# Linear attention and two MLPs: raw weights of the second network loaded in halves at other steps, an earlier v and weight block, the first k maxima as a tree

### Which function is being tuned?

```python
q_s = exp(q - max(q, axis=-1));  q_s = q_s / (sum(q_s, -1) + 1e-9)
k_s = exp(k - max(k, axis=2));   k_s = k_s / (sum(k_s, 2) + 1e-9)      # softmax along the sequence
kv = einsum('bhsd,bhse->bhde', k_s, v)
x = einsum('bhsd,bhde->bhse', q_s, kv)                                 # 8 batches, 8 heads, 576 rows, 64
x = x.transpose(0, 2, 1, 3).reshape(4608, 512)
h = x @ w_in                                                           # 512 x 2048
x = (maximum(h, 0) + alpha * minimum(h, 0)) @ w_out                    # 2048 x 512
h = x @ w_in2                                                          # 512 x 1024
solu = h * softmax(h);  ln = (solu - mean) / sqrt(var + 1e-6) * g_ln
out = ln @ w_out2                                                      # 1024 x 512
```

### What does the change do?

- The raw weights (`load_ws`) come in two halves each, at steps 14 and 15 of chunks 2, 4 and 5 (the first pair of halves stays at chunk 0, step 15), where they came whole at (2, 11), (4, 7) and (5, 7). Two piece slots, (2, 13) and (4, 13), are left free, and the pieces behind them move on.
- In chunk 0 the last part of the next v is issued at step 6, not 7, and the last block of `w_in` at step 10 ahead of the next q, not at step 11 behind it.
- For the first batch, k's maxima over four rows are taken by two elementwise maxima, not by one reduction; the maximum of q's rest stands ahead of the copy of `acols`.
- The last tile's second store is issued by ScalarE, not by SyncE.

```diff
+        ktops_ok = sem("ktops_ok")
...
         WS_AT = (1, 6, 10, 13)
         WS_W2, WS = 14, 14 + NF2
-        WS_LOADS = {(0, 15): 0, (2, 11): 1, (4, 7): 2, (5, 7): 3}
+        WS_FREE = ((2, 13), (4, 13))
+        WS_STEPS = {at: n for n, at in enumerate((c, f) for c in range(1, 7) for f in WS_AT if (c, f) not in WS_FREE)}
+        WS_LOADS = {(0, 15): (0, 2), (2, 14): (2, 3), (2, 15): (3, 4), (4, 14): (4, 5), (4, 15): (5, 6),
+                    (5, 14): (6, 7), (5, 15): (7, 8)}
...
-                self.wait_in = 16 * (NF // 4) + (32 if self.first else 16)
+                self.wait_in = 16 * (NF // 4) + 32
...
-            if c > 0 and f in WS_AT and 4 * (c - 1) + WS_AT.index(f) < WS:
-                return Piece(4 * (c - 1) + WS_AT.index(f))
-            return None
+            return Piece(WS_STEPS[c, f]) if (c, f) in WS_STEPS else None
...
-            def load_ws(n):
+            def load_ws(n, half):
+
                 if n == 0:
                     sp.wait_ge(w_lo, NF)
-                else:
-                    sp.wait_ge(ws_lo, (7, WS_W2, WS_W2 + 4)[n - 1])
+                elif n < 3:
+                    sp.wait_ge(ws_lo, (7, WS_W2)[n - 1])
+                else:
+                    sp.wait_ge(ws_lo, WS_W2 + 2 + 2 * half)
                 if n < 2:
-                    for half in range(2):
-                        row = (2 * half + n) * P
-                        sp.dma_start(wst[:, 2 * half:2 * half + 2, :].rearrange("p a n -> p (a n)"),
-                                     w_in2[row:row + P, :]).then_inc(ws_in[n], 16)
-                else:
-                    row = 4 * (n - 2) * P
-                    sp.dma_start(wst[:, :, :], w_out2[row:row + 4 * P, :].rearrange("(a p) n -> p a n", p=P)
-                                 ).then_inc(ws_in[n], 16)
+                    row = (2 * half + n) * P
+                    sp.dma_start(wst[:, 2 * half:2 * half + 2, :].rearrange("p a n -> p (a n)"),
+                                 w_in2[row:row + P, :]).then_inc(ws_in[n], 16)
+                else:
+                    row = (4 * (n - 2) + 2 * half) * P
+                    sp.dma_start(wst[:, 2 * half:2 * half + 2, :],
+                                 w_out2[row:row + 2 * P, :].rearrange("(a p) n -> p a n", p=P)).then_inc(ws_in[n], 16)
...
-                    if c == 0 and f + 4 < NF:
+                    if c == 0 and f + 4 < NF - 1:
                         load_w(f + 4)
                     if f > 0:
                         store_g(c, f - 1)
-                    if c == 0 and 3 <= f <= 7:
+                    if c == 0 and 3 <= f <= 6:
                         load_v_part(1, f - 3)
+                    if c == 0 and f == 6:
+                        load_v_part(1, TT)
...
                         store_qz(b, 1)
+                        if c == 0:
+                            load_w(NF - 1)
                         if b + 1 < B:
                             load_q(b + 1)
...
                     if (c, f) in WS_LOADS:
-                        load_ws(WS_LOADS[c, f])
+                        for part in range(*WS_LOADS[c, f]):
+                            load_ws(part // 2, part % 2)
...
-                    for i in range(2):
+                    for i in range(1 if 2 * n + t == TILES - 1 else 2):
...
+            act.wait_ge(o_ok, TILES)
+            act.dma_start(out[B * S - REM:B * S, :], ost[REM:P, 1, :]).then_inc(o_st[1], 16)
...
+                part = main(K[b % 2])[:, n * HH:(n + 1) * HH, :, :]
+                if b == 0:
+                    tops = kmt[:, :].rearrange("p (h t d) -> p h t d", h=HH, t=2)
+                    if n == 1:
+                        dve.wait_ge(kmain_ok, 1)
+                    nc.vector.tensor_tensor(tops, part[:, :, 0:2, :], part[:, :, 2:4, :], ALU.max).then_inc(ktops_ok, 1)
+                    dve.wait_ge(ktops_ok, n + 1)
+                    nc.vector.tensor_tensor(kmax[:, n * HH * D:(n + 1) * HH * D].rearrange("p (h d) -> p h d", h=HH),
+                                            tops[:, :, 0, :], tops[:, :, 1, :], ALU.max).then_inc(kmain_ok, 1)
+                    return
...
             k_max(0)
+            q_max(0, 0)
             dve.wait_ge(at_done, 1)
             nc.vector.tensor_copy(acols[:, :], ps_h[:, 1, 0:NF + NF2]).then_inc(acols_ok, 1)
             dve.wait_ge(acols_ok, 1)
             nc.vector.tensor_scalar(nslope[:, :], slope, -1.0, 1.0, ALU.mult, ALU.add).then_inc(acols_ok, 1)
-            q_max(0, 0)
```

More of the change, by code:

```diff
@@ L1298, in k_main @@
                     dve.wait_ge(kt_done, min(b, 2))
+                part = main(K[b % 2])[:, n * HH:(n + 1) * HH, :, :]
[8 more added lines that the diff above has]
+                    return
                 nc.vector.tensor_reduce(kmax[:, n * HH * D:(n + 1) * HH * D].rearrange("p (h d) -> p h d", h=HH),
-                                        main(K[b % 2])[:, n * HH:(n + 1) * HH, :, :].rearrange("p h t d -> p h d t"),
+                                        part.rearrange("p h t d -> p h d t"),
                                         AX_X, ALU.max).then_inc(kmain_ok, 1)
```

### What did one profiled run look like?

The page is one execution under the profiler, slowest core; times in us unless marked ns, Lnnn a source line. Parts: engine busy times, 40 slices in busy tenths (PEclk is TensorE's granted clock), DMA queues, the critical chain, the costliest instruction groups (busy, mean ns, idle before and its releaser), DMA issues.

```text
span 1207.1 us, 16162 instructions
## 1 busy us (share of the span) xinstructions
PE 1187.6 (98%) x6013; PEld 982.4 (81%) x6013; DVE 891.2 (74%) x1165; ACT 538.2 (45%) x744; POOL 309.1 (26%) x233
## 2 busy tenths in 40 slices
PE   7999999999999999999999999999999999999998
PEld 6878887887888888888888888898788888888886
DVE  7768777786775475977769777686898787878772
ACT  4534534434354344443444344443556464545452
POOL 5722414132242000000000000036544535353310
PEclk8999999999999999999999999999999999999999
DMA  9998877869874735264270542498346545454444
GB/s 231 255 259 260 244 254 217 271 202 273 270 237 166 266 133 191 96 205 144 83 239 28 189 159 70 142 290 266 122 149 192 176 134 174 136 177 130 145 153 129
DMA packets 211918, 225.07 MB, mean 186 GB/s; under 512 B 63208, under 2 KB 148224, under 8 KB 211712
## 3 DMA queue, kind: packets, MB, share of 16 engines
q1 hardware_dynamic: 206064, 212.50, 56.4%
q0 software_dynamic: 5728, 11.53, 3.3%
q10 hardware_dynamic: 48, 0.01, 0.0%
HBM read 128.51 MB, written 95.48 MB: 186 GB/s over the span
## 4 chain that ended last, share of the span: by engine, by line
PE 83%; DVE 8%; DMA 4%; issue 2%; SPq 2%; ACT 1%; POOL 0%; ACTq 0%; DVEq 0%
PE ps_y L1965 9%; PE ps_y L1966 9%; PE ps_y L1967 9%; PE ps_y L2051 5%; PE ps_y L2053 5%; PE ps_y L2055 5%; PE ps_y L2109 5%; PE ps_y L2111 5%; PE ps_y L2110 5%; PE ps_m L2053 3%; PE ps_m L2055 3%; PE ps_m L2051 3%; PE ps_m L2090 2%; PE ps_m L2094 2%; PE ps_m L2092 2%
## 5 line engine op out<-in xcount | busy, mean ns | idle before, releaser
L1965 PE MATMUL ps_y<-X,W 128*128 128x512 f32 x576 | 227.2, 394 | 0.0
L1967 PE MATMUL ps_y<-X,W 128*128 128x512 f32 x576 | 224.6, 390 | 0.0
L1966 PE MATMUL ps_y<-X,W 128*128 128x512 f32 x576 | 224.6, 390 | 0.0
L1421 DVE SCALAR_TENSOR_TENSOR gst<-gst,nslope,ps_y 128x512 f32<-128x512 f32 x144 | 104.4, 732 | 113.4 <-ACT gst L993 113.0
L993 ACT ACTIVATE gst<-ps_y 128x512 f32<-128x512 f32 x144 | 85.8, 596 | 225.6 <-PE ps_y L1967 166.4
L854 POOL TENSOR_TENSOR x2r<-x2r 128x256 f32<-128x256 f32 x18 | 25.2, 1401 | 406.9 <-DMA x2r<-x_scratch 406.9
L1965 PEld LDWEIGHTS ps_y<-X,W 128*128 128x128 f32 x576 | 108.4, 188 | 23.5
L1967 PEld LDWEIGHTS ps_y<-X,W 128*128 128x128 f32 x576 | 108.3, 188 | 22.9
L1966 PEld LDWEIGHTS ps_y<-X,W 128*128 128x128 f32 x576 | 108.4, 188 | 21.8
L2051 PE MATMUL ps_y<-rh,WOc 128*128 128x512 f32 (+1 forms) x320 | 117.9, 369 | 1.1 <-DVE rl L1583 1.1
L2053 PE MATMUL ps_y<-rl,WOc 128*128 128x512 f32 (+1 forms) x320 | 117.7, 368 | 0.0
(11 more groups left out here) (189 smaller groups left out, 2534.6 us busy)
## 6 DMA issues: line engine op xcount, KB each, us to landing
g_scratch<-gst SPq DMA_DIRECT2D x144, 256.0 KB, 3.6
RX<-g_scratch SPq DMA_DIRECT2D x36, 512.0 KB, 3.6
z_scratch<-zb SPq DMA_DIRECT2D x36, 512.0 KB, 3.5
zt<-z_scratch SPq DMA_DIRECT2D x144, 128.0 KB, 2.8
ws_scratch<-whl SPq DMA_DIRECT2D x22, 512.0 KB, 4.5
RY<-g_scratch SPq DMA_DIRECT2D x18, 512.0 KB, 4.6
RZ<-g_scratch SPq DMA_DIRECT2D x18, 512.0 KB, 4.7
x2r<-x_scratch SPq DMA_DIRECT2D x18, 512.0 KB, 5.1
```

The lines of the kernel that those rows point to most:

```text
L1421: nc.vector.scalar_tensor_tensor(gst[:, n % 3, :], gst[:, n % 3, :], nslope[:, f:f + 1], ps_y[:, f % 4, :], ALU.mult, ALU.add).then_inc(g_ ...
L1965: nc.tensor.matmul(o, W1[:, f, 0, a, :], x[:, 0, a, :], start=(a == 0), stop=False)
L1966: nc.tensor.matmul(o, W1[:, f, 0, a, :], x[:, 1, a, :], start=False, stop=False)
L1967: mm = nc.tensor.matmul(o, W1[:, f, 1, a, :], x[:, 0, a, :], start=False, stop=(a == KT - 1))
```

### How long did it take before?

| | |
|---|---|
| median of 3 runs | 1206.9 us (1206.75 to 1207.3) |
| the profiled execution: its own time | 1208.86 us |
| its span | 1207.1 us |
| TensorE busy | 1187.6 us (98%) |
| VectorE busy | 891.2 us (74%) |
| ScalarE busy | 538.2 us (45%) |
| GpSimd busy | 309.1 us (26%) |
| moved by DMA | 225.07 MB, mean 186 GB/s |
| the chain that ended last | PE 83%, DVE 8%, DMA 4%, issue 2%, SPq 2%, ACT 1% |

### What happened to the run time?

Run time stayed within half a per cent, down by 0.25%.

The changed kernel took 1203.73 us (median of 9, 1203.38 to 1206.27) against 1207.4 us for the kernel before beside it (median of 9): ratio 0.9975, 95% interval 0.9966 to 0.9985, so about 3.0 us less by the ratio; the two medians lie 3.7 us apart, as the changed kernel's nine times fall into two groups (1203.4 to 1203.7 and 1205.2 to 1206.3 us). Timed again in a later session it had ratio 0.9957 (0.9942 to 0.9972), about 5.2 us less. The two intervals overlap only narrowly, so one session's figure is good to a microsecond or two. The profiled execution had a span of 1204.0 us against 1207.1; it is one of the longer ones of its kernel (1205.8 us against a median of 1203.73), as that of before is (1208.86 against 1207.4).

What follows compares the result with a forecast made beforehand. The prediction took TensorE, busy 98% of the span, as the bound. Its terms 1.2 + 1.3 + 3.4 + 0.7 + 0.5 summed to 7.1 us, of which it took 5.9: 1201.0 us, between 1199.2 and 1203.8.

Steps and rivals of the forecast that it cites:

- Raw weights behind the reads of the turned q: Chunk 2: moving the 1 MB load behind the last read removes a 1.9 us qTl wait and 1.5 us of half clock, 3.4 us.
- The kvf wait in chunk 4: Chunk 4, step 7: moving the raw weights' load from among slow g stores removes most of a 0.9 us wait, 0.7 us.
- The two waits in chunk 0: First chunk: issuing v's last part and the last weight block sooner removes TensorE waits of 0.5 and 0.8 us, 1.3 us.
- The first k maxima: At the start, where everything waits for them: halves near 1.15 us each instead of two reductions taking 3.71 us, counted as 1.2 us.
- The end: Last four stores, 2.38 us to issue from one queue: moving one to ScalarE's queue saves 0.5 us, though transfers may bound it.
- The discount of 1.2 us for what comes back: Whole kernel: shifted starts let other transfers collide, so 5.9 us of the summed 7.1 us was taken.
- a way to lose with the same mechanism: Weights' halves delay v or weight pieces; new TensorE waits at half clock in three chunks, 3 us each, near 1209 us; slower: 0.03.

### Why was the prediction right or wrong?

Faster was right. The size was not: 5.9 us forecast, 3.0 us measured by the ratio in the session of the result (3.7 by the medians), and about 5.2 us (ratio 0.9957 of 1207) in a second one. The main cause of what was measured is the raw weights' move: with it alone the kernel took 0.9963 of the time before, 4.5 us less. Two steps failed; in the two profiles compared they cost 5.7 us of the 7.1 that the forecast had added up, and the other parts gave 1.8 us more than forecast. In chunk 0 TensorE did not keep the 1.3 us it was given: it met a new wait of 2.4 us for the turned q and ran at a lower clock behind it, so that 2.8 us were lost there. At the start the shorter k maxima gained nothing, as v's last part set the start.

- **Raw weights behind the reads of the turned q, -3.4 us forecast: right.** The 1.9 us for qTl in chunk 2 and the granted clock of 0.50 behind it were gone in all eight profiles with the move, in which TensorE was busy for 30.00 of the 30 us from 180 to 210 (28.07 before). The two k-v products around it (in chunks 1 and 3) came closer by 4.1 us. The waits account for 1.9 us and the clock for 3 x 0.50 + 3 x 0.05 + 3 x 0.02 = 1.7 us of that; the other 0.5 us are not accounted for.
- **The kvf wait in chunk 4, -0.7 us: right.** Kvf is the scaled product of k and v. Before, the 1024 KB load stood ahead of g stores that took 8.9 us to land (the median of that stretch); they took 3.9 after. The wait of 0.8 us went, and 1.1 us were gained from chunk 3 to chunk 6.
- **The two waits in chunk 0 (0.5 us for v's last part, 0.8 us behind the last block of `w_in`), -1.3 us: this step failed, by what stood behind it.** They went, but the step took for granted that TensorE would find its next operands when it came sooner. It had had 0.5 to 0.7 us in hand: qTl's first part (qTl is the low part of the turned q) was ready at 76.1 us, and the weights of the product that needs it were loaded at 76.56 us, its multiplication started at 76.78. In the changed kernel TensorE came to that multiplication 0.9 us sooner, at 75.9 us, but qTl's first part was ready 2.1 us later, at 78.2: 0.9 + 2.1 less what it had in hand gives the wait of 2.4 us. Of these 2.1 us, 0.4 are the later start of the whole kernel, 0.6 a later store of the turned q, and 1.1 the reads, which landed 13.1 us behind that store and not 12.0. The wait and 1.7 us of lower clock (mean 0.57 from 80 to 83 us) turned -1.3 into +2.8 us in the profile. With the block put back alone the wait for qTl was 0 and a wait of 1.4 us stood ahead of the product with the rests of the rows. With the block ahead of q the wait for qTl was 2.4, 2.0, 1.2 + 0.3 and 0.8 us in four executions; with the block behind q it was 0 in four. In either order block and q both stand ahead of the reads, and with the block ahead of q the reads landed 11.9 to 13.1 us behind the store, with it behind 11.9 to 12.1. So with the block ahead TensorE meets the same transfers one step later; why they were slower in two of these four executions stays open.
- **Of that step, the 0.5 us ahead of chunk 0's k-v product was chance.** With v's last part in its old place and the raw weights moved, that wait was not there either, in three kernels, one profile of each.
- **The first k maxima, -1.2 us: wrong.** The step took the maxima to set the start. A half went from 1.86 to 1.1 us, but TensorE's k-v product needs v too, whose last part was issued at 12.3 to 13.3 us and landed 4.7 to 5.5 us later, at most 0.2 us ahead of the product, in nine executions. In the kernel before, the exp of k that the product waits for had ended 0.7 us ahead of it. Before, the product started 5.17 us behind that issue, after it 5.16 us, and with the reductions put back 5.32 us. The 0.2 us of idle time there stood on no engine's row, only as "issue", and the chain of the work that ended last ran through warm-up products that fill exactly such a wait, so the maxima looked like the cause. The first product of `w_in` started 0.4 us later than before, as v was issued 0.44 us later; that is no effect of the change, as in a second profile of the changed kernel v was issued at 12.32 us, as before, and that product started at 27.82 us (27.89 before).
- **The end, -0.5 us: right.** 4.71 us from the last copy's start to the end of the span, 5.25 before. The Trainium skill, page "DMA: Bandwidth & Descriptors", section "Issuing engines are not separate DMA queues", says that a second issuing engine saves only the issuing; the trace agrees: 1.75 us in place of 2.38 are spent on it, 0.6 us, and the end came 0.5 us sooner. This move was not timed alone.
- **The discount of 1.2 us for what comes back** was the right kind of doubt with too small a size. The forecast also named a way to lose with the same mechanism, a new TensorE wait with a lower clock, but in the chunks with the moved raw weights, where none came.
- The remaining 0.7 us or so of gain, at waits for `zl` and `rl` in the last stages (1.7 and 1.1 us before, 1.3 and 0.8 after), were not forecast. They vary between executions of one kernel (1.6 and 1.1 in the changed kernel's second profile), so nothing shows that they are an effect of the change.

In all: +0.4 (start) + 2.8 (chunk 0) - 4.1 (chunk 1 to chunk 3) - 1.1 (chunk 3 to chunk 6) - 1.2 (rest, of it 0.5 at the last stores) = -3.2 us, against 3.1 in the spans. The sum forecast had -1.2, -1.3, -3.4, -0.7 and -0.5.

What stays open: how often the lower clock follows the wait. At this place it did with 2.4 us and not with 2.0, 1.2 or 0.8; elsewhere it did with 1.9 us (chunk 2, before) and with 3.4 us (for X, with the next q loaded behind the reads). The first session's nine times fall into 1203.4 to 1203.7 us (five, mean granted clock 0.997 to 0.999) and 1205.2 to 1206.3 us (four, 0.995 to 0.998), which fits a lower clock in some of them, but only one, of the longer kind, has a trace that shows where; and the ratios of the kernels with the block's move (0.9975, 0.9970, 0.9957, 0.9959) and without it (0.9963, 0.9956, 0.9959) can't be told apart, each being good to 0.001 to 0.0015. That the new wait cost time is therefore shown in the profiles, not in the medians.

### What carries over to other kernels?

When a wait of the bound engine is taken away, it comes to its next operands that much sooner: read from the trace how long those had lain ready, as that is all that the step can earn before the next wait. A load moved out of a crowded stretch earns, if its new place has time in hand (the raw weights here); a load moved within it only changes who waits (the block of `w_in`, and q). Work ahead of a join is worth shortening only if it is the last to arrive, and warm-up products in front of a join hide which one that is, so measure from the issue of each transfer.

### What did the runs show of the hardware?

The same wait of TensorE, for qTl in chunk 0, cost nothing more than itself in three executions (2.0, 1.2 and 0.8 us, clock 1.00 from 60 to 90 us) and 1.7 us more in another (2.4 us, mean 0.57 from 80 to 83 us). Transfers landed later with more bytes ahead of them on the one issuing queue: the turned q's first eight reads, the same bytes each time, had landed 9.8 us or less behind the store they depend on without 1.15 MB of q ahead of them, and 11.9 to 13.1 us with it, and g stores took 8.9 us behind a 1 MB load and 3.9 us without it. Between the issue of the first v's last 128 KB and the product that needs it 4.8 to 5.6 us passed in nine executions, and 4.7 to 5.5 until it had landed.
